# Fused linear attention, soft mixture and routed experts: first steps of attention reordered, their loads issued in another order

### What does this kernel compute?

```python
for t in range(S):
    cur = np.einsum('bhd,bhe->bhde', u[None] * kt, vt)
    y[:, :, t] = np.einsum('bhd,bhde->bhe', rt, state + cur)
    state = w[None, :, :, None] * state + np.einsum('bhd,bhe->bhde', kt, vt)
```

### Which lines change?

At the start:
- SyncE, and no longer ScalarE, issues the first four value tiles, each ahead of the keys of the same tile.
- VectorE makes `dec_s`, the zero columns of `state` and `vn`, rt of tile 0 and then also kt of tile 0, before its step 0. GpSimd waits for that kt and begins with kt of tile 1.
- TensorE does `decay_by_token` ahead of the first score, and 8 products of the identity with itself behind it.

In each step, ScalarE issues its half of the raw tile n+3 at the head of the step and not at its end.

At the end, the diagonal part of the last tile is written to other parts of PSUM (`last_dt_ps`, `last_dn_ps`, in the bank of the keys' products) and goes ahead of the last from_state; VectorE does own_step of tile 23 ahead of x_step of tile 22. In the soft mixture, VectorE does `low_of_c(2)` ahead of `take_h1t(1)`.

```diff
-    RL_REP = 12
+    RL_REP, KEEP = 12, 8
+        last_dt_ps, last_dn_ps = bank[KV][:, P:2 * P], bank[KV][:, 2 * P:3 * P]
+            def first_v(n):
+                sp.dma_start(vn[n][:, 0:DM], v_nat[0, n]).then_inc(v_in[n], 16)
+            first_v(0)
             load_nat(0)
             first_raw(sp, 2)
+            first_v(1)
             load_nat(1)
             first_raw(sp, 3)
+            first_v(2)
             load_nat(2)
+            first_v(3)
             load_nat(3)
...
             pool.wait_ge(tables, 1)
-            decayed_k(0)
+            pool.wait_ge(kt_ready, 1)
             chunks(pool, step)
...
-            def own_step(c, b, n):
+            def own_step(c, b, n, at=dn_ps):
...
-                    dve.wait_ge(tables, 1)
...
-                    dve.tensor_tensor(dec_sv, dec_k[:], bcast(w128[:], 2, C), ALU.mult).then_inc(dec_s_ready, 1)
-                    for s in range(B):
-                        dve.memset(state[s][:, PAIRS * D:SW], 0.0)
-                        last = dve.memset(vn[s][:, DM:VW], 0.0)
-                    last.then_inc(vn_padded, 1)
                     dve.wait_ge(masks, 4)
...
+            dve.wait_ge(tables, 1)
...
             decayed_r(0)
+            dve.tensor_tensor(kt[0][:], k_raw[0], dec_k[:], ALU.mult).then_inc(kt_ready, 1)
             chunks(dve, step)
...
             own_step(NCHUNK - 1, B - 2, end - 2)
+            own_step(NCHUNK - 1, B - 1, end - 1, last_dn_ps)
             x_step(NCHUNK - 1, B - 2, end - 2)
-            own_step(NCHUNK - 1, B - 1, end - 1)
...
             low_of_c(1)
+            low_of_c(2)
             take_h1t(1)
-            low_of_c(2)
             low_of_c(3)
...
             first_raw(act, 0)
-            for n in range(NV):
-                act.dma_start(vn[n][:, 0:DM], v_nat[0, n]).then_inc(v_in[n], 16)
...
                 looped = c > 0
+                if NRAW <= c * B + b + AHEAD_RAW < NCHUNK * B:
+                    load_second_half(c * B + b + AHEAD_RAW)
...
-                if NRAW <= c * B + b + AHEAD_RAW < NCHUNK * B:
-                    load_second_half(c * B + b + AHEAD_RAW)
...
+            take_dt(last, B - 1, end - 1, last_dt_ps)
             take_y(last, B - 1, end - 1, True)
-            take_dt(last, B - 1, end - 1)
...
-            def own_by_channel(c, b, n):
+            def own_by_channel(c, b, n, to=dt_ps):
...
+                elif to is dt_ps:
+                    pe.wait_ge(dv_ready, n)
                 else:
-                    pe.wait_ge(dv_ready, n)
+                    pe.wait_ge(state_ready, KVN)
...
+                if one is None:
+                    decay_by_token()
                 score(c, b, c * B + b)
                 if one is None:
-                    decay_by_token()
+                    keep_warm(KEEP, YT)
...
+            own_by_channel(NCHUNK - 1, B - 1, end - 1, last_dt_ps)
             from_state(NCHUNK - 1, B - 1, end - 1)
             from_scores(NCHUNK - 1, B - 1, end - 1)
-            own_by_channel(NCHUNK - 1, B - 1, end - 1)
+            own_by_token(NCHUNK - 1, B - 1, end - 1, to=last_dn_ps)
             by_token(NCHUNK - 1, B - 2, end - 2)
-            own_by_token(NCHUNK - 1, B - 1, end - 1)
...
-            pe.wait_ge(state_ready, KVN)
```

More of the change, by code:

```diff
@@ L679, in state_step @@
                 last.then_inc(state_ready, 1)
-            def own_step(c, b, n):
+            def own_step(c, b, n, at=dn_ps):
                 dve.wait_ge(dn_done, n + 1)
                 dve.wait_ge(v_in[b], 16 * (c + 1))
-                own = dn_ps.rearrange("p (q m) -> p q m", m=UW)[:, :, 0:HALVES]
+                own = at.rearrange("p (q m) -> p q m", m=UW)[:, :, 0:HALVES]
                 dve.tensor_tensor(x[:, tile_of(c, b), 0:DM].rearrange("p (q h d) -> p q h d", h=HALVES, d=D),
@@ L717, in step @@
                 if n == 0:
-                    dve.wait_ge(tables, 1)
-                    dec_sv = dec_s[:].rearrange("p h c -> p (h c)")[:, 0:PAIRS * C].rearrange("p (q c) -> p q c", q=PAIRS)
-                    dve.tensor_tensor(dec_sv, dec_k[:], bcast(w128[:], 2, C), ALU.mult).then_inc(dec_s_ready, 1)
-                    for s in range(B):
-                        dve.memset(state[s][:, PAIRS * D:SW], 0.0)
-                        last = dve.memset(vn[s][:, DM:VW], 0.0)
-                    last.then_inc(vn_padded, 1)
                     dve.wait_ge(masks, 4)
@@ L740, in top_of @@
                 return dve.tensor_reduce(stat[:, c:c + 1], lt[:, c], AX, ALU.max)
+            dve.wait_ge(tables, 1)
+            dec_sv = dec_s[:].rearrange("p h c -> p (h c)")[:, 0:PAIRS * C].rearrange("p (q c) -> p q c", q=PAIRS)
+            dve.tensor_tensor(dec_sv, dec_k[:], bcast(w128[:], 2, C), ALU.mult).then_inc(dec_s_ready, 1)
+            for s in range(B):
+                dve.memset(state[s][:, PAIRS * D:SW], 0.0)
+                last = dve.memset(vn[s][:, DM:VW], 0.0)
+            last.then_inc(vn_padded, 1)
             decayed_r(0)
+            dve.tensor_tensor(kt[0][:], k_raw[0], dec_k[:], ALU.mult).then_inc(kt_ready, 1)
             chunks(dve, step)
@@ L962, in take_xt, with take_dt @@
                 act.activation(xt[b][:].rearrange("p k c -> p (k c)"), bank[at][:, 0:KD * C], ACT.Copy).then_inc(xt_ready, 1)
-            def take_dt(c, b, n):
+            def take_dt(c, b, n, at=dt_ps):
                 act.wait_ge(dt_done, n + 1)
@@ L968, in take_dt @@
                     act.wait_ge(dn_done, n)
-                act.activation(dt[:], dt_ps, ACT.Copy).then_inc(dt_ready, 1)
+                act.activation(dt[:], at, ACT.Copy).then_inc(dt_ready, 1)
             def take_lt(c):
@@ L1197, in own_by_channel, with own_by_token @@
                     pe.wait_ge(u_in, 32)
+                elif to is dt_ps:
+                    pe.wait_ge(dv_ready, n)
                 else:
-                    pe.wait_ge(dv_ready, n)
+                    pe.wait_ge(state_ready, KVN)
                 for q in range(PAIRS):
-                    last = pe.matmul(dt_ps[UW * q:UW * (q + 1)], u_pair[:, q, :], rk[:, q, :], start=True, stop=True,
+                    last = pe.matmul(to[UW * q:UW * (q + 1)], u_pair[:, q, :], rk[:, q, :], start=True, stop=True,
                                      skip_group_check=True)
                 last.then_inc(dt_done, 1)
-            def own_by_token(c, b, n, logits_of=None):
+            def own_by_token(c, b, n, logits_of=None, to=dn_ps):
                 pe.wait_ge(dt_ready, n + 1)
@@ L1209, in own_by_token @@
                     pe.wait_ge(lt_ready, logits_of + 1)
-                pe.transpose(dn_ps, dt[:], ident[:]).then_inc(dn_done, 1)
+                pe.transpose(to, dt[:], ident[:]).then_inc(dn_done, 1)
             def from_scores(c, b, n):
```

### Where does the old version spend its time?

One profiled execution on the slowest core, in us unless ns is written; L12 is line 12 of the kernel. 1 busy time (PEld: TensorE's weight loads), 2 busy tenths in 40 slices (PEclk: granted clock), 3 DMA queues, 4 the chain that ended last, 5 costly groups with the idle time before them and its releaser, 6 DMA issues.

```text
span 307.4 us, 8762 instructions
## 1 busy us (share of the span) xinstructions
PE 292.5 (95%) x3214; PEld 242.7 (79%) x3215; DVE 182.9 (60%) x410; ACT 85.8 (28%) x181; POOL 62.4 (20%) x104
## 2 busy tenths in 40 slices
PE   7699999999999999999989999999999999999993
PEld 7588787788888777644644877999999999899992
DVE  4779989989989797446232686443252433525232
ACT  1023232222223132513211776221322222222220
POOL 1666644466445330200000010000000000000000
PEclk9879999999999999999999999999999999999999
DMA  6998899898879979999999349902020020200202
GB/s 166 261 217 264 255 232 265 237 268 259 217 215 281 288 219 412 393 427 426 425 348 366 134 168 378 373 9 102 0 102 0 0 102 0 102 0 0 102 0 102
DMA packets 31312, 62.39 MB, mean 203 GB/s; under 512 B 4912, under 2 KB 22960, under 8 KB 30256
## 3 DMA queue, kind: packets, MB, share of 16 engines
q1 hardware_dynamic: 27824, 56.70, 55.9%
q10 hardware_dynamic: 3456, 5.25, 6.5%
HBM read 52.49 MB, written 9.44 MB: 201 GB/s over the span
## 4 chain that ended last, share of the span: by engine, by line
PE 88%; DVE 5%; issue 2%; DMA 2%; SPq 1%; ACT 1%; DVEq 0%
PE ps L1495 12%; PE ps L1496 11%; PE ps L1497 11%; PE ps L1225 8%; PE ps L1169 8%; PE ps L1248 4%; PE ps L1189 4%; PE ps L1506 4%; PE ps L1374 3%; PE ps L1393 3%; PE ps L1256 3%; PE ps L1237 3%; PE ps L1201 3%; DMA raw<-rT 2%; PE ps L1473 2%
## 5 line engine op out<-in xcount | busy, mean ns | idle before, releaser
L887 DVE SCALAR_TENSOR_TENSOR h_lo<-ps,h_hi 128x512 fp32r<-128x512 f32 x48 | 32.7, 690 | 65.0 <-ACT h_hi L1078 65.0
L1495 PE MATMUL ps<-w_hi,h_hi 128*128 128x384 f32 x192 | 65.5, 341 | 1.0 <-issue 0.5
L1496 PE MATMUL ps<-w_lo,h_hi 128*128 128x384 f32 x192 | 64.5, 336 | 0.0
L1497 PE MATMUL ps<-w_hi,h_lo 128*128 128x384 f32 x192 | 64.3, 335 | 0.0
L1078 ACT ACTIVATE h_hi<-ps 128x512 fp32r<-128x512 f32 x48 | 28.2, 599 | 80.5 <-PE ps L1506 74.5
L594 POOL TENSOR_TENSOR kt<-raw,dec_k 128x512 f32<-128x512 f32 x24 | 32.9, 1372 | 52.7 <-DMA raw<-rT 52.6
L1495 PEld LDWEIGHTS ps<-w_hi,h_hi 128*128 128x128 f32 x192 | 36.0, 188 | 5.3 <-issue 3.5
L1496 PEld LDWEIGHTS ps<-w_lo,h_hi 128*128 128x128 f32 x192 | 36.0, 188 | 1.3
L1497 PEld LDWEIGHTS ps<-w_hi,h_lo 128*128 128x128 f32 x192 | 36.0, 188 | 0.0
L1169 PE MATMUL ps<-rt,kt 48*128 48x128 f32 x384 | 29.1, 293 | 1.9 <-POOL kt L594 1.1
L731 DVE TENSOR_TENSOR at<-ps,mask 128x1024 f32<-128x1024 f32 x24 | 29.2, 1215 | 0.8 <-PE ps L1169 0.8
(11 more groups left out here) (187 smaller groups left out, 372.3 us busy)
## 6 DMA issues: line engine op xcount, KB each, us to landing
w_first<-w1a SPq DMA_DIRECT2D x8, 768.0 KB, 6.6
w_first<-w2a SPq DMA_DIRECT2D x8, 768.0 KB, 7.2
a_slot<-w1a SPq DMA_DIRECT2D x4, 1536.0 KB, 14.3
x_slot<-w2a SPq DMA_DIRECT2D x3, 1536.0 KB, 13.1
out<-x SPq DMA_DIRECT2D x1, 4608.0 KB, 15.2
out<-x SPq DMA_DIRECT2D x24, 192.0 KB, 1.9
kn<-k_nat SPq DMA_DIRECT2D x20, 192.0 KB, 4.9
vn<-v_nat SPq DMA_DIRECT2D x20, 192.0 KB, 5.8
```

Source lines behind the costliest of these rows:

```text
L887: dve.scalar_tensor_tensor(out=h_lo[f % HB][:], in0=bank[4 + f % HB], scalar=0.0, in1=h_hi[f % HB][:].bitcast(F32), op0=ALU.max, op1=ALU.s ...
L1495: pe.matmul(bank[t][:, 0:DM], hh, w2_hi[:, f, :], start=(f == 0), stop=False)
L1496: pe.matmul(bank[t][:, 0:DM], hh, w2_lo[:, f, :], start=False, stop=False)
L1497: last = pe.matmul(bank[t][:, 0:DM], hl, w2_hi[:, f, :], start=False, stop=(f == FT - 1))
```

### How long did it take before?

| what | value |
|---|---|
| median of 3 executions | 310.39 us (307.48 to 310.54) |
| the profiled execution | 309.16 us, span 307.4 us |
| mean granted clock of TensorE | 0.987 of full speed |
| busy: PE, DVE, ACT, POOL | 95%, 60%, 28%, 20% of the span |
| HBM read, written | 52.49 MB, 9.44 MB |
| end of attention | about 128 us |

### What happened to the run time?

Run time went down by 0.75%.

| | before | after |
|---|---|---|
| median (executions) | 309.06 us (20) | 307.46 us (20) |
| lowest to highest | 307.48 to 311.25 | 305.16 to 311.26 |
| ratio to before, 95% interval | | 0.9925 [0.9899, 0.9951] |
| profiled execution, its span | 309.16, 307.4 | 306.82, 305.1 |
| mean granted clock | 0.987 | 0.992 |

What follows compares the result with a forecast made beforehand. TensorE was taken to bound the kernel. 1.05 + 2.9 - 0.3 - 0.6 + 0.3 + 0.75 = 4.1 us off the profiled 309.16 gave 305.1, and 305.2 for the median; range 303.0 to 308.3.

Steps and rivals of the forecast that it cites:

- What bounds: Whole kernel: TensorE holds 88% of the chain; only shortening its list or its few standstills can pay.
- First score to second: Start: earlier dec_s brings the second score at 12.15 instead of 13.20; 1.05 us gained.
- The clock: First 20 us: the products keep TensorE at full clock; 2.9 us gained, if nothing else becomes last.
- What becomes late next: Start, behind the second score: raw tiles 2 and 3 arrive behind value issues; 0.3 us given back.
- Rival 1: Start: SyncE's queue is last, raw tiles 2 and 3 keep their delay after issue; time 307.2, chance 0.12.
- Each step's loads: Step loop: ScalarE's loads at the head move kt next to rt, with some collisions on VectorE; 0.6 us lost.
- Rival 3: Step loop: GpSimd's kt and ks hold VectorE, 0.45 per stopped step, up to 313.1; chance 0.10.
- Last tile and low_of_c(2): End of attention and soft mixture: reordered work removes TensorE waits; 0.3 and 0.75 us gained.
- late parts: End of attention and soft mixture, the reorderings there: 0.3 and 0.75 us gained.
- wide range: Whole kernel: 303.0 to 308.3 us, leaving out the slower tail and the worse part of the falling-clock case.
- rivals 1 and 2: Start: SyncE's queue is last, 307.2, chance 0.12; the clock falls all the same, 308.0 or 309.8, chance 0.12.

Runs made afterwards that it cites:

- e7: The kernel before with only the new order of the last tile and of low_of_c(2); median 307.25 us, ratio 0.9893.
- e10: The kernel before with only the new order of the last tile and of low_of_c(2), run a second time; median 307.90 us, ratio 1.0005.
- e11: The kernel before with ScalarE's half of the raw tiles issued at a step's head, nothing else; median 308.46 us, ratio 1.0025.
- e3: The changed kernel without the 8 products of the identity behind the first score; median 306.91 us, ratio 0.9929.
- e4: The changed kernel with ScalarE's half of the raw tiles issued at a step's end again; median 307.01 us, ratio 0.9875.
- e5: The changed kernel itself, run again; median 306.66 us, ratio 0.9900.
- e6: The changed kernel with 6 more products of the identity ahead of the score of tile 4; median 308.37 us, ratio 0.9969.
- e9: The changed kernel with the last tile's diagonal part and low_of_c(2) as before the change; median 308.88 us, ratio 1.0025.
- e1: The changed kernel with the first four value tiles back on ScalarE's queue; median 305.01 us, ratio 0.9878.
- e12: The changed kernel with value tiles on ScalarE's queue, SyncE's raw tiles 4 and 5 earlier, kt behind rt for six tiles; median 304.59 us, ratio 0.9894.
- e8: The changed kernel with first value tiles on ScalarE's queue and GpSimd's kt held until rt of the same tile is done; median 305.02 us, ratio 0.9861.
- e2: The changed kernel with SyncE issuing raw tile 4 ahead of value and keys of tile 3; median 306.48 us, ratio 0.9893.

### Why was the prediction right and where it failed?

**What bounds.** Right in the main: the end of attention and `low_of_c(2)`, named as places where TensorE stands still, gave time in every trace, and the start gave time that was then mostly lost. A third place, VectorE's own_step in the loop, gave some too.

**First score to second.** The score starts at 9.58 as before, not at 9.2, and the second at 12.65, not 12.15: 0.55 won instead of 1.05. VectorE got to `dec_s` later: `dec_k` ended at 7.42, where the forecast took the 6.77 of the earlier trace rows. That 6.77 is the earliest of all traces; it was 7.42 to 7.93 in the others, in e7, e10 and e11 with the old start as well. The 8 products took from 10.67 to 12.7, 2.05 where 1.78 was taken. That they keep the second score back by about 0.5 was right: the mask multiply ends at 12.10.

**The clock.** Right up to 25 us: 1.00, and own_by_channel of tile 1 at 17.05, where 16.8 was named. From the second score to it 2.69 was won, where 2.9 was taken. e3 shows what the products are worth by themselves: 1.27 at tile 1 and nothing at tile 4. A clock term counts only as long as TensorE stays what is last, and "if nothing else becomes last" was the condition that failed.

**What becomes late next: this is the step that failed.** It gave back 0.3 and looked at raw tiles 2 and 3. Tile 2 came as forecast (kt starts on its data at 12.46; 12.5 to 13 were named), tile 3 0.8 later (16.80 instead of 16, and 17.7 to 18.0 in e4, e5 and e6). But SyncE's list goes on: its half of raw tile 4 had four value issues ahead of it and one issue that took about 1 us longer than its like, so it was issued 2.8 later than before and landed 6.61 after that. In the profiled execution 3.39 was lost between tile 1 and tile 4, more than the 3.24 gained, where 0.3 had been taken: 0.61 up to tile 2, where rt and kt of tile 3 collide, 1.30 up to tile 3 with the stop before score 4, and 1.48 up to tile 4, most of it at half clock. In e5, which kept the clock, 2.60 was lost, and in e9 1.71. e1 and e12 show the place in the list as the cause of the stop; the half clock isn't shown to follow from it each time. Rival 1 named this mechanism, "SyncE's queue is last", and its 307.2 is nearer to the measured 307.46 than the forecast. It had the tile wrong too, since own_by_channel of tile 1 came at 17.05 and not at its 18.7. A walk to the point where both kernels do the same in every queue, not to the first tile, would have found it.

**Each step's loads.** Taken as 0.6 lost; the two traces show 0.8 won from tile 4 to tile 22, with no stop over 0.2 after. Of that, 0.45 is the stop at 58.09 and 0.34 a stop of before at 103.10 of the kind in the last section, which the loads have nothing to do with as far as is known. The argument held that kt would come next to rt, and that rt would start a little ahead; the sum still took a loss, though being first is what protects VectorE. Rival 3's lock is real, but in after it acts in the first steps, where kt starts ahead of rt (tiles 2, 3 and 5), and not in the loop. By e8 its price was about 0.65 a step in the two steps that e8 mends.

**Last tile and low_of_c(2).** Taken 0.3 and 0.75, measured 0.55 and 0.85; the first is even above the bound of 0.47 that the prediction gave it. The wait of 0.78 is gone; the timeline of after has the products right behind:

```profile
158.31 0.55 PE L1412 MATMUL ps<-ident,so 128*128 128x128 f32 x3
...
158.79 1.08 PE L1361 MATMUL ps<-ident,comb 128*32 128x128 f32 x32
```

**Sum.** By stage, forecast and found: start 3.65 and -0.15; loop -0.6 and 0.84; late parts 1.05 and 1.40; the rest 0 and 0.2. That is 4.1 and 2.3. Two errors of opposite sign made the total look better than its parts. The forecast's own range, 303.6 to 306.5, doesn't hold the measured 307.46. The wide range does, because it was drawn out to 308.3 for rivals 1 and 2, and the gain of over 1% that had 0.66 didn't come. That the total comes as near as it does is luck in part: the start kept next to nothing of its 3.65, and a loop that won instead of losing made up for some of it.

### What carries over to other kernels?

Moving issues from one queue to another delays everything behind them: follow the list until the last transfer that the start needs, not until the first that was late. A gain of clock or of an early start is only kept if the next tiles are there, and products put into a wait keep the clock but delay what stands behind them once the wait is shorter than they are. One trace of a start is one draw: look at a second before naming what it keeps. Where two engines hold each other up, let the one on the path begin first, by what releases the other.

### What did the runs show of the hardware that was not expected?

**Now and then one issue takes over 1 us instead of 0.4, whatever it issues.** `phi` took 0.43 before and 1.38 after. But it isn't `phi`: with the same list, `phi` took 0.43 in e3 and e4, and the raw issue behind it 1.25 and 1.10; in e5 it was the keys' issue ahead, with 1.81, and in e2 the second raw issue, with 1.88 at 14.58. All seven traces whose SyncE list begins as in after have one such issue there, and it ends between 16.37 and 16.81. Later it can hit both queues at once: in e9 SyncE's issue at 25.81 took 1.65 and ScalarE's at 25.84 took 1.63. What causes it stays open. The four value issues (0.43 to 0.59) and this one longer issue put raw tile 4's issue back by 2.8 us.

**TensorE stops in the middle of a group of products.** The timeline of e5 around 67 us:

```profile
65.50 0.60 PE L1176 MATMUL ps<-rt,kt 48*128 48x128 f32 x5
67.33 0.94 PE L1176 MATMUL ps<-rt,kt 48*128 48x128 f32 x11 [1.23 <-issue]
```

Between the fifth and the sixth product of one score TensorE waits 1.23 for nothing that the profile shows. e9 has 1.50 at 67.71, e2 1.51 at 66.80, e8 0.96 at 65.93 and e6 0.93 at 88.12; with the smaller ones, of 0.34 to 0.81, there are eleven in seven of the 14 traces, one of them in before (0.34 at 103.10). After, e1 and e12 have none. Each of the eleven has a 20 KB packet of the instruction queue (q8) some 2 to 3 us before TensorE goes on, whatever the stop's length: the transfers of e5 from 64 to 66 us list it.

```profile
q8 instruction: 1, 0.02, 2.9%
```

But after has 13 such packets from 30 to 120 us and no stop. So a packet goes with each stop, most packets have none, and what makes the difference stays open. Such stops can make executions of one kernel differ, and a loop's length is best read with them set apart: between after and e5, one kernel, the whole 0.6 us lies ahead of tile 22, and e5's stop is longer than that.

**The spread between groups of runs is wider than an interval.** One kernel had 0.9893 [0.9839, 0.9948] and 1.0005 [0.9965, 1.0044]. For effects below 1% a stage's length in the traces told more than the times where it repeats: behind tile 22, to 0.02 us over 14 traces. In the start it doesn't: own 4 was at 33.59, 32.90 and 32.06 in three traces with one and the same start, and there a single pair of traces misleads too.
